# Attention output formed as channel by token in partition halves, u on the diagonal of the scores, W2 rounded earlier

**Trace summary.** How to read it: one execution, slowest core, us unless ns; L and a number is a source line. 1 busy time by engine, 2 the same in 40 slices (tenths; PEclk the granted TensorE clock), 3 DMA queues, 4 the chain that set the end, 5 groups by cost and what they waited for, 6 DMA issues and landing times.

```text
span 997.0 us, 13385 instructions
## 1 busy us (share of the span) xinstructions
PE 963.6 (97%) x4642; PEld 791.5 (79%) x4642; DVE 410.5 (41%) x828; ACT 484.9 (49%) x815; POOL 289.4 (29%) x232
## 2 busy tenths in 40 slices
PE   6889999999999999999999968999999999999998
PEld 5767888888888888888887856788888888888887
DVE  7945555555554555555424543311212212113111
ACT  2244666655666676566688732323333333333322
POOL 6634521112122111111000336533333333333332
PEclk9997999999999999999999988999999999999999
DMA  7521111111211111111110121000000000000000
GB/s 305 194 91 53 48 48 48 47 47 53 89 48 47 47 47 47 47 47 48 45 51 0 48 80 32 1 1 32 0 32 0 0 32 0 0 32 0 32 1 32
DMA packets 9535, 46.20 MB, mean 46 GB/s; under 512 B 1184, under 2 KB 1312, under 8 KB 6432
## 3 DMA queue, kind: packets, MB, share of 16 engines
q1 hardware_dynamic: 9504, 45.82, 12.8%
HBM read 41.09 MB, written 4.72 MB: 46 GB/s over the span
## 4 chain that ended last, share of the span: by engine, by line
PE 90%; DVE 3%; ACT 3%; POOL 2%; issue 2%; DMA 1%; SPq 0%; DVEq 0%; POOLq 0%; ACTq 0%
PE acc L1054 25%; PE h L1041 13%; PE h L1043 13%; PE h L1042 13%; PE acc L1058 12%; PE y_ps L1023 4%; PE a_ps L995 4%; PE a_ps L999 3%; PE y_ps L1018 2%; POOL w_sb L398 1%; PE y_ps L971 1%; ACT hidden L534 1%; DMA ring<-loads 1%; POOL g_sb L406 1%; DVE g_sb L828 0%
## 5 line engine op out<-in xcount | busy, mean ns | idle before, releaser
L1054 PE MATMUL acc<-g_sb,w_sb 128*128 128x512 f32 x1152 | 300.8, 396 | 0.0
L1054 PEld LDWEIGHTS acc<-g_sb,w_sb 128*128 128x128 f32 x1152 | 211.0, 188 | 41.7
L1041 PE MATMUL h<-x_sb,w_sb 128*128 (+1 forms) x576 | 231.2, 401 | 9.2 <-POOL w_sb L398 7.5
L1042 PE MATMUL h<-x_sb,w_sb 128*128 (+1 forms) x576 | 226.6, 393 | 0.0
L1043 PE MATMUL h<-x_sb,w_sb 128*128 (+1 forms) x576 | 226.5, 393 | 0.0
L406 POOL TENSOR_TENSOR g_sb<-hidden,g_sb 128x512 fp32r<-128x512 f32 x96 | 123.4, 1287 | 241.1 <-ACT g_sb L508 241.1
L837 DVE SCALAR_TENSOR_TENSOR hidden<-h,hidden 128x512 f32<-128x512 f32 x96 | 66.5, 692 | 302.1 <-ACT hidden L566 284.4
L566 ACT ACTIVATE hidden<-h 128x512 f32<-128x512 f32 x96 | 57.4, 598 | 267.8 <-PE h L1043 267.8
L1058 PE MATMUL acc<-g_sb,w_sb 128*128 128x512 f32 x576 | 163.5, 392 | 4.6 <-POOL g_sb L406 4.3
L508 ACT ACTIVATE g_sb<-hidden 128x512 fp32r<-128x512 f32 x192 | 117.7, 626 | 83.0 <-PE acc L1058 47.4
L1041 PEld LDWEIGHTS h<-x_sb,w_sb 128*128 128x128 f32 x576 | 109.9, 191 | 31.8 <-POOL w_sb L398 7.9
(11 more groups left out here) (116 smaller groups left out, 931.9 us busy)
## 6 DMA issues: line engine op xcount, KB each, us to landing
ring<-loads SPq DMA_DIRECT2D x22, 1152.0 KB, 5.2
x_sb<-weights SPq DMA_DIRECT2D x16, 384.0 KB, 6.1
ring<-weights SPq DMA_DIRECT2D x16, 384.0 KB, 3.3
out<-x_sb SPq DMA_DIRECT2D x5, 768.0 KB, 3.3
hidden<-loads SPq DMA_DIRECT2D x1, 1152.0 KB, 9.1
x_sb<-loads SPq DMA_DIRECT2D x1, 1152.0 KB, 11.1
out<-ring SPq DMA_DIRECT2D x3, 256.0 KB, 2.1
u_sb<-u_rows SPq DMA_DIRECT2D x1, 192.0 KB, 2.7
```

Of the source, the lines that this page charges most:

```text
L1041: nc.tensor.matmul(h_ps[i][:, :], wt[0], xs[0], start=k == 0, stop=False)
L1042: nc.tensor.matmul(h_ps[i][:, :], wt[0], xs[1], start=False, stop=False)
L1054: nc.tensor.matmul(acc[c][:, :], w_sb[:, part, f, DM + c * P:DM + (c + 1) * P], g_sb[:, i, 0, :], start=f == 0 and part == 0, stop=False)
```

**Old kernel.**

| what | value |
|---|---|
| median of three runs | 1006.71 us (1005.19 to 1007.15) |
| the profiled execution | 998.74 us, span 997.0 us |
| TensorE busy | 963.6 us (97%) |
| VectorE, ScalarE, GpSimd busy | 410.5, 484.9, 289.4 us |
| 0 to 55 us (attention of tile 0) | TensorE 42.58 us busy, VectorE 43.61 |
| 90 to 545 us | TensorE 228.92 of 230 and 224.44 of 225 us busy |
| 575 to 620 us (passage to the second MLP) | TensorE 33.11 of 45 us busy, granted clock 0.85 |
| scores of one unit, four passes | from 195.00 to 195.42 us, then the state's update |
| third group of W2 roundings on VectorE | starts at 600.49 us |

**Task.**

```python
for t in range(S):
    cur = np.einsum('bhd,bhe->bhde', u[None] * kt, vt)
    y[:, :, t] = np.einsum('bhd,bhde->bhe', rt, state + cur)
    state = w[None, :, :, None] * state + np.einsum('bhd,bhe->bhde', kt, vt)
x = y.transpose(0, 2, 1, 3).reshape(B * S, H * D)
h = x @ moe_w_in;  x = (h * np.tanh(softplus(h))) @ moe_w_out
h = np.maximum(x @ moe2_w_in, 0.0);  out = (h * h) @ moe2_w_out
```

**Patch.** The matmuls of v with the masked scores and of the state with r are turned round: v (or the state) is the weight and the scores (or r) stream, so the output comes as channel by token, the two heads of a pair in partitions 0 to 47 and 64 to 111. No transposes follow. The state holds each head's 48 by 48 block only, and the update multiplies each head by itself into its own half. u's part, du, is put on the diagonal of the masked scores, so GpSimd's product and VectorE's addition go. Of the four head pairs, three go straight into x; the fourth pair's channels are rounded in x3_sb and moved by six small DMAs per batch into the unused partitions (48 to 63 and 112 to 127) of the three, and the rows of W1 are laid out to match. TensorE waits for these transfers (x_in) where it takes up a tile. The rounding of W2 on VectorE in the last tile of the first MLP comes ahead of the gating instead of behind the rests.

```diff
             def mask_scores(j, u):
...
-                for i in range(2):
-                    op = nc.vector.tensor_tensor(at_sb[:, u % 2, i, :], banks(j, u)[0][i], mask[:, :], ALU.mult)
+                nc.vector.tensor_tensor(at_sb[:, u % 2, :, :], banks(j, u)[0],
+                                        mask[:, :].unsqueeze(1).broadcast_to([P, 2, CHUNK]),
+                                        ALU.mult).then_inc(scored, 1)
+                dve.wait_ge(scored, n + 1)
+                if p == 0:
+                    dve.wait_ge(du, BATCH * j + b + 1)
+                for i in range(2):
+                    h = 2 * p + i
+                    op = nc.vector.scalar_tensor_tensor(out=at_sb[:, u % 2, i, :], in0=ident[:, :],
+                                                        scalar=du_sb[:, b % 2, h:h + 1], in1=at_sb[:, u % 2, i, :],
+                                                        op0=ALU.mult, op1=ALU.add)
                 op.then_inc(masked, 1)
...
             def unit_first(j, u):
...
-                    op = nc.tensor.matmul(kv[0:PROWS, :], kn, vn, start=True, stop=True)
+                    for i in range(2):
+                        h = 2 * p + i
+                        op = nc.tensor.matmul(kv[HPAD * i:HPAD * (i + 1), :],
+                                              loaded(j, b)[:, KN0 + h * HPAD:KN0 + (h + 1) * HPAD],
+                                              loaded(j, b)[:, VN0 + h * HD:VN0 + (h + 1) * HD],
+                                              start=True, stop=True)
...
             def unit_last(j, u):
...
-                    nc.tensor.matmul(y[:, 2 * p * HD:2 * (p + 1) * HD], rt[0:PROWS, :], st_sb[0:PROWS, b, p, :],
-                                     start=True, stop=False, skip_group_check=True)
...
-                    op = nc.tensor.matmul(y[:, h * HD:(h + 1) * HD], at_sb[:, u % 2, i, :],
-                                          loaded(j, b)[:, VN0 + h * HD:VN0 + (h + 1) * HD],
-                                          start=tile0, stop=True, skip_group_check=True)
+                    op = nc.tensor.matmul(y[part_of(i), :], loaded(j, b)[:, VN0 + h * HD:VN0 + (h + 1) * HD],
+                                          at_sb[:, u % 2, i, :], start=True, stop=tile0, skip_group_check=True)
+                if not tile0:
+                    for i in range(2):
+                        op = nc.tensor.matmul(y[part_of(i), :], st_sb[part_of(i), b, p, :], rt[part_of(i), :],
+                                              start=False, stop=True, skip_group_check=True)
...
+            def spread(j, b):
+                sp.wait_ge(x_rest, BATCH * j + b + 1)
+                cols = slice(b * CHUNK, (b + 1) * CHUNK)
+                for g in range(KT):
+                    for i in range(2):
+                        rows = slice(HPAD * i + HD, HPAD * (i + 1))
+                        src = x3_sb[HPAD * i + X3 * g:HPAD * i + X3 * (g + 1), b % 2, :, :]
+                        sp.dma_start(x_sb[rows, at(j % 2), :, g, cols].rearrange("p o a t -> p (o a) t").bitcast(F32),
+                                     src.bitcast(F32)).then_inc(x_in, 16)
...
             pe.wait_ge(x_rest, BATCH)
+            pe.wait_ge(x_in, 16 * MOVES * BATCH)
...
+                    if last_tile(j) and i:
+                        for m in range(GROUP):
+                            round_w2(GROUP * (i - 1) + m)
                     for f in range(GROUP * group, GROUP * (group + 1)):
                         if last_tile(j) and tile is not j:
                             squared(tile, f)
...
-                    if last_tile(j) and i:
-                        for m in range(GROUP):
-                            round_w2(GROUP * (i - 1) + m)
```

More of the change, by code:

```diff
@@ L49 @@
 QE = HD // QUARTERS
+X3 = HD // KT
+MOVES = 2 * KT
 PIECE = 32
@@ L70, in build @@
         ring = sb("ring", [P, 2, LCOLS])
-        y_sb = sb("y_sb", [P, DM])
+        x3_sb = sb("x3_sb", [P, 2, 2, CHUNK], F32R)
         dq_sb = sb("dq_sb", [P, DM])
-        dv_sb = sb("dv_sb", [P, DM])
-        du_sb = sb("du_sb", [P, HEADS])
+        du_sb = sb("du_sb", [P, 2, HEADS])
         at_sb = sb("at_sb", [P, 2, 2, CHUNK])
-        st_sb = sb("st_sb", [P, BATCH, PAIRS, 2 * HD])
+        st_sb = sb("st_sb", [P, BATCH, PAIRS, HD])
         pw_sb = sb("pw_sb", [P, PAIRS, CHUNK + 1])
@@ L88, in build @@
         general = sb("general", [1, 1], mybir.dt.int32)
-        acc = [ctx.enter_context(nc.psum_tensor(f"acc{c}", [P, TOK], F32)) for c in range(KT)]
+        acc01 = ctx.enter_context(nc.psum_tensor("acc01", [P, 2, TOK], F32))
+        acc2 = ctx.enter_context(nc.psum_tensor("acc2", [P, TOK], F32))
+        acc = [acc01[:, 0, :], acc01[:, 1, :], acc2[:, :]]
         h_ps = [ctx.enter_context(nc.psum_tensor(f"h{i}", [P, TOK], F32)) for i in range(2)]
-        a_ps = ctx.enter_context(nc.psum_tensor("a_ps", [P, 512], F32))
+        ab_ps = ctx.enter_context(nc.psum_tensor("ab_ps", [P, 2, 512], F32))
         y_ps = ctx.enter_context(nc.psum_tensor("y_ps", [P, 512], F32))
-        b_ps = ctx.enter_context(nc.psum_tensor("b_ps", [P, 512], F32))
+        a_ps, b_ps = ab_ps[:, 0, :], ab_ps[:, 1, :]
         x2_flat = x2_sb[:, :, :, :].rearrange("p a b c -> p (a b c)")
@@ L103, in build @@
         zeros = at_sb[:, 0, 1, :]
-        turn_a, turn_b = y_sb[:, :], at_sb[:, 1, 0, :]
+        turn_a = hidden[:, :, :].rearrange("p a b -> p (a b)")[:, LCOLS:LCOLS + DM]
+        turn_b = at_sb[:, 1, 0, :]
         room = x2_sb[:, :, :, :].rearrange("p a b c -> p (a b c)")
@@ L156, in build @@
         du = sem("du")
-        dv = sem("dv")
+        scored = sem("scored")
+        cleared = sem("cleared")
+        x_in = sem("x_in")
         unit = sem("unit")
@@ L161, in build @@
         av = sem("av")
-        y_done = sem("y_done")
-        y_t = sem("y_t")
         x_round = sem("x_round")
@@ L202, in banks, with part_of @@
         def banks(j, u):
-            b, p = divmod(u, PAIRS)
-            first, second, y = a_ps, b_ps, y_ps
+            both, y = ab_ps, y_ps
             if isinstance(j, int) and j == 0:
                 if u % 2:
[L210 to L214, removed]
+                    both = acc01
+                if u // PAIRS % 2:
+                    y = acc2
+            kv0 = CHUNK + HD * (u % 2)
+            return both[:, :, 0:CHUNK], both[:, 0, kv0:kv0 + HD], y
         def y_parts(j, b):
-            return banks(j, b * PAIRS)[2][:, 0:DM].rearrange("p (g t) -> p g t", g=KT)
+            return banks(j, b * PAIRS)[2][0:PROWS, :].rearrange("p (g t) -> p g t", g=PAIRS)
+        def part_of(i):
+            return slice(HPAD * i, HPAD * i + HD)
         def batch_after(j, b):
@@ L296, in load @@
                 sp.wait_ge(av, PAIRS * n)
-                sp.wait_ge(dv, n)
                 dst = ring[:, b % 2:b % 2 + 1, :]
@@ L325, in stream @@
                 reload_w1(f)
-            load(1, 0)
-            reload_w1(W1STAGE + W1_DVE)
-            load(1, 1)
-            for f in range(W1STAGE + W1_DVE + 1, FT):
+                if f == W1STAGE + 2:
+                    load(1, 0)
+                    spread(0, 0)
+            load(1, 1)
+            spread(0, 1)
+            reload_w1(W1STAGE + W1_DVE)
+            reload_w1(W1STAGE + W1_DVE + 1)
+            spread(0, 2)
+            reload_w1(W1STAGE + W1_DVE + 2)
+            spread(0, 3)
+            for f in range(W1STAGE + W1_DVE + 3, FT):
                 reload_w1(f)
-            load(1, 2)
-            load(1, 3)
+            for b in range(2):
+                load(1, b + 2)
+                spread(1, b)
             with sp.Fori(2, TILES) as j:
@@ L335, in stream @@
                     load(j, b)
+                    spread(*((j - 1, b + 2) if b < 2 else (j, b - 2)))
             sp.wait_ge(av, UNITS * TILES)
-            sp.wait_ge(dv, BATCH * TILES)
+            for b in range(2, BATCH):
+                spread(TILES - 1, b)
             for f in range(FT):
@@ L428, in batch @@
                 nc.gpsimd.tensor_tensor(dq_sb[:, :], dq_sb[:, :], u_sb[:, :], ALU.mult).then_inc(rku, 1)
[L430 to L439, removed]
             def mlp1_tile(j):
@@ L450, in mlp1_tile @@
                             split_weights(w1_stage, w1_in, f)
-                    if following:
-                        batch_end(*following)
                     if last_tile(j) and i:
@@ L458, in _ @@
             batch(0, 0)
-            batch_end(0, 0)
             batch(0, 1)
@@ L462, in _ @@
             for b, slices in enumerate((range(4, 6), range(6, 7), range(7, W1_EARLY)), 1):
-                batch_end(0, b)
                 for f in slices:
@@ L467, in _ @@
                     batch(*((0, 3), (1, 0))[b - 1])
-            batch_end(1, 0)
             for b in (1, 2):
                 batch(1, b)
-                batch_end(1, b)
             mlp1_tile(0)
@@ L495, in round_x @@
             def round_x(j, b):
-                act.wait_ge(y_t, BATCH * j + b + 1)
```

(89 more changed lines are left out.)

**Effect.** New time over old: 1.0165, so slower.

The changed kernel takes 1022.57 us (median of 4 runs, 1019.8 to 1025.11) against 1005.95 us before (4 runs, 1004.71 to 1007.15): ratio 1.0165, 95% interval 1.0133 to 1.0197. It is 16.6 us slower; 992 us, and a range of 977 to 1008, were predicted.

A forecast was written before the change was run, and what follows sets the result against it. From 90 to 545 us TensorE is busy without a break, so matmuls alone set the time there. Gains 8 + 7 + 8 less 4 make 19 us, some 15 trusted: 992 us against 1005.95 before, range 977 to 1008.

The forecast's parts named there:

- the start: Ahead of the first MLP: 3 to 4 us waiting for small transfers, plus a third VectorE masking operation; 4 us lost.
- the unit's matmuls: Attention unit's state and output matmuls: eight passes take 0.43 to 0.6 us instead of 0.70; 8 us saved over 80 units.
- The transposes: Three transposes per batch go; they delay the next matmuls by about 0.3 us; 7 us saved over 24 batches.
- The W2 rounding: Passage to second MLP: rounding moved forward shortens the 7.5 us wait about 3 us, removes the 4.3; 8 us with clock.
- The rival named in the prediction: Halves don't overlap, eight passes cost 0.86 us, 13 us lost; transfers cost 6; about 1011 us; slower overall given 0.16.

**Why the prediction was wrong.**

Predicted were 992 us, against 1005.95 us before; measured 1022.57 us. Two steps failed: the start was priced at 4 us lost, and cost 24.0; the unit's matmuls were to save 8 us, and cost some 10.

The main cause is the start, the attention of the first tile and what follows on it, where TensorE has no MLP matmuls to fill waits with: putting u on the diagonal adds two VectorE operations between every unit's scores and its output, and the small transfers of the fourth pair's channels hold up the rounding. Without the diagonal (u's part left out) the changed kernel took 1008.06 us (14.5 less), with the transfers issued earlier and waited for by halves 1013.07 us (9.5 less), with both 998.62 us (24.0 less). With only the W2 rounding moved the old kernel took 990.99 us, so the rest of the change cost 31.6 us; the two account for 24.0 of them.

**The transposes: right.** 7 us were expected from dropping them. Dropped alone (with the W2 rounding already moved) they gave 990.99 - 984.13 = 6.9 us, 1.45 us in each tile's period of 90.36 us.

**The W2 rounding: right in its mechanism, too small.** 8 us were expected, from two waits of TensorE at the passage: one for the rest of x2 (the part of the second MLP's input that rounding leaves over), which would no longer be taken behind the rounding of W2, and one for GpSimd, which would be done with W2 in time. Moved alone it took the kernel from 1005.33 to 990.99 us, 14.3 us; the waits of 7.5 and 4.3 us at the passage became one of 4.2 us. The term was read from one execution of 998.74 us, which was short for this kernel; against that one the gain is 7.7 us, so the forecast fits the trace it was read from. What the longer executions lose besides goes in part with a lower mean clock (0.981 to 0.983 of full speed against 0.986); where it is lost isn't shown.

**The matmuls of a unit: the wrong sign.** The step was: eight passes of 128 columns against 48 weight columns take 0.43 to 0.6 us if the halves of the partitions overlap, instead of 0.70 us, so 0.1 us is saved per unit. The halves do overlap (the two heads' first passes start 0.006 us apart); but the eight take 0.70 us too. In the changed kernel's TensorE weight loads and matmuls (start us, length us; PEld is the weight load):

```profile
199.59 0.86 PE L1066 MATMUL acc<-g_sb,w_sb 128*128 128x512 f32 x3
200.37 0.17 PEld L1028 LDWEIGHTS y_ps<-at_sb,ring 128*48 128x48 f32 x4 [0.36 <-issue]
200.38 0.42 PE L1028 MATMUL y_ps<-at_sb,ring 128*48 128x128 f32 x4
200.73 0.17 PEld L1032 LDWEIGHTS y_ps<-ring,st_sb 48*48 48x48 f32 x4 [0.18 <-issue]
200.73 0.42 PE L1032 MATMUL y_ps<-ring,st_sb 48*48 48x128 f32 x4
201.08 0.30 PEld L995 LDWEIGHTS ab_ps<-ring 48*128 48x128 f32 x4 [0.18 <-issue]
201.08 0.49 PE L995 MATMUL ab_ps<-ring 48*128 48x128 f32 x4
```

The same place in the kernel before (the state's matmuls behind the MLP's):

```profile
193.62 0.85 PE L1058 MATMUL acc<-g_sb,w_sb 128*128 128x512 f32 x3
194.08 0.42 PEld L1018 LDWEIGHTS y_ps<-st_sb,ring 112*128 112x128 f32 x2
194.30 0.36 PE L1018 MATMUL y_ps<-st_sb,ring 112*128 112x96 f32 x2
```

Before, the weights of the state were loaded 0.22 us ahead of their matmul, under the MLP's last one, and from the start of the MLP's last three to the attention's first it was 0.68 us. After, the load starts only where the matmul does, and it is 0.79 us. That repeats wherever the cut of the array changes, from whole to halves of columns, to quarters, to halves of rows: five times per unit instead of twice. At all 250 changes of the cut recorded from 205 to 481 us the load starts within 0.002 us of its matmul, and so it does at the 96 changes from 180 to 450 us in the kernel before, where it was there to be read. Where the cut stays, the load starts 0.03 to 0.23 us ahead. The Trainium skill says in "TensorEngine Tiling (Array Packing)", Key Properties, that changing the tiling mode drains TensorE; these starts agree. With the diagonal left out and the transfers early, a tile still took 92.29 us, against 88.91 us in the kernel before without its transposes, so the new form of the matmuls (turned products, and the state updated by halves) costs 3.4 us per tile, 0.21 us for each of its 16 units, 10.1 us in tiles 1 to 3, and more than ate the transposes. From the last MLP matmul ahead of a whole unit to the second one behind it, it is 2.04 us instead of 1.88 us, at all 36 such places of these tiles; where the output matmuls stand alone between MLP matmuls, four times per tile, it is 1.37 instead of 1.13 us. How that divides among the changes of the cut was not tried alone, so that the changes are the whole of it isn't shown; 0.11 us per unit is the gap above.

**The start: the size.** The step was: 3 to 4 us for the transfers, and the third masking operation named but given no price of its own. Measured are 9.5 us for the transfers and 14.5 us for the diagonal.

- The transfers. Six per batch took 3.9 to 4.1 us of the queue alone and stood behind reloads of W1 that waited for VectorE: batch 0's, ready at 30.84 us, were issued at 41.40 us, ScalarE waited 10.21 us for them, and TensorE 6.64 us at the end of that chain. Only the wait ahead of the first MLP was forecast, and that came (5.6 us); it was still there (6.7 us) with both causes gone. The first MLP then started at the end of that wait, at 56.10 us, no earlier than the 55.92 us before, though the transposes of the first tile were gone.
- The diagonal. The two operations read two operands from SBUF each. In the first 75 us, 34 of them kept VectorE busy for 24.1 us, 0.75 us each on average; a pair took 0.61 us with GpSimd idle and 2.27 us with GpSimd at work. With the masked product left in PSUM, so that one operand came from there, a pair took 0.60 us beside a running GpSimd operation, and the kernel 1004.88 us instead of 1013.07 us. So at least 8.2 us are the collision; the other 6.3 us are the operations and a later release of TensorE in that run. The Trainium skill, "SBUF — State Buffer", Who interferes with whom, states that a VectorE instruction with two SBUF inputs contends with a GpSimd instruction that reads SBUF, and one with at most one, outside the 2-port perf modes, does not; these pairs agree with both. The price could have been read before: in the old trace the rest of x2, an operation on two SBUF operands, took 0.69 us at 547.83 us and 2.17 us beside GpSimd at 582.35 us.

**The rival named in the prediction** (1011 us, since the halves would not overlap and the transfers would cost 6 us) had the right side, in part by luck: the halves do overlap, the matmuls lose all the same, and the diagonal is not in it.

The sum by runs: 1005.3 - 14.3 (W2 rounding moved) - 6.9 (transposes left out) + 14.5 (the other parts of the change with neither the diagonal nor the late transfers: the matmul form, the wait ahead of the first MLP, the rest) + 14.5 (diagonal) + 9.5 (transfers) = 1022.6 us. Each term is the difference of two runs, so the sum closes by itself; of the first 14.5 us, 10.1 are the three full tiles, and the rest was not told apart.

**What to carry to other kernels.**

Price an operation that moves onto VectorE by which memories its operands come from and by what GpSimd does at that moment, and ask what else TensorE has to do meanwhile: in the stages with MLP matmuls the added operations cost nothing (a tile takes 92.29 us with them and without). Count how often a unit changes the cut of the array before narrower matmuls are taken for faster ones. A transfer added to a queue is issued when all that stands ahead of it has had its wait, and a counter over all transfers makes a double buffer single. Parts of a change are worth timing apart: here one loop moved gave 14.3 us, and was hidden under a loss of 31.6.

**What the runs showed of the hardware.**

Operations on two SBUF operands grew up to nearly fourfold beside GpSimd (0.61 to 2.27 us for a pair), and not at all with one operand in PSUM (0.60 us). Two fp32 matmuls in different column halves do run together, but at every change of the array's cut the weight load starts with its matmul (within 0.002 us) instead of 0.03 to 0.23 us ahead of it. Six SBUF-to-SBUF transfers of 16 KB occupied the issuing queue for 3.9 to 4.1 us in the first 75 us of the changed kernel; the median from issue to landing was 1.8 us.
